# First layer of a two-layer network by seven products of half matrices, tokens in two groups of 768, rows normalised before they are turned

## The diff under test

The 2048 hidden features are taken in pairs of chunks (256), the tokens in two groups of 768, of two halves of 384. With the model width also cut into two halves of 256, the first layer is for each pair a product of 2 by 2 blocks. The first pair takes the eight block products; the other 15 take seven, of sums and differences of blocks (Winograd's form of Strassen's method). Each product is 6 matmuls of 384 columns. GpSimd makes the four sums of the weights, VectorE adds up the products (five additions a pair), ScalarE copies one out of its bank. The sums of the tokens' blocks are made once for a group. The second layer is the same matmuls in another order. ScalarE now normalises the rows (times the inverse deviation, plus a shift) before they are turned, so the statistics of a group's rows come before its first product, and the final scaling is gone. `transformed_means` is gone. The core of the diff:

```diff
-GT = 4
-GN = GT * P
+GT = ST
 GROUPS = NT // GT
-assert GROUPS == 3
-TURN_AT = {7: (0,), 9: (1,), 11: (2,), 13: (3,)}
-NORMALISED = (1, 2, 0)
-TILES = (0, KC, 1, KC + 1) + (KC + 2, ST + KC, ST + KC + 1, ST + KC + 2) + (2, ST, ST + 1, ST + 2)
+QP = MC // 2
+PAIRED = GROUPS * QP
+TH = GT // 2
+HN = TH * P
+YT = KC + ST
+TILES = (0, 1, 2, KC, KC + 1, KC + 2) + (YT, YT + 1, YT + 2, ST, ST + 1, ST + 2)
 NATURAL = [n for n in range(NT) if TILES[n] % ST < KC]
 MIRRORED = [n for n in range(NT) if TILES[n] % ST >= KC]
-DEVIATE_AT, INVERT_AT = 13, 15
+OUT = 4
+assert GROUPS == B and PAIRED == 16
+PLAIN, PRODUCTS, RING, M2_RING = 8, 7, 5, 3
+OWN, DOWN, ACROSS, BOTH = range(4)
+MADE = ((OWN, DOWN, ACROSS, BOTH), (OWN, BOTH, DOWN, ACROSS))
+TAKEN = (OWN, BOTH, DOWN, ACROSS)
+F_OF, T_OF = {OWN: 0, DOWN: 1, ACROSS: 0, BOTH: 1}, {OWN: 0, DOWN: 0, ACROSS: 1, BOTH: 1}
+SHARES = (2, 2, 2, 2, 2, 1, 1)
+TURN_AT = {3: (0, 0), 4: (0, 2), 5: (1, 0), 6: (1, 2)}
...
+        m1_raw = a(2 * 2 * DM).rearrange("p (b c n) -> p b c n", b=2, c=DC)
+        m1_sum = a(2 * 4 * 2 * P).rearrange("p (b j c n) -> p b j c n", b=2, j=4, c=2)
+        raw = [a(2 * HN).rearrange("p (c n) -> p c n", c=2) for _ in range(5)]
...
+            def weight_sums(q):
+                pool.wait_ge(m1_in[q % 2], 16 * (q // 2 + 1))
+                if q > 2:
+                    pool.wait_ge(m1l_ok, sets_before(q - 1))
+                w, (both, both_less, less_down, rest) = m1_raw[:, q % 2], (m1_sum[:, q % 2, j] for j in range(4))
+                pool.tensor_tensor(both, w[:, 0:2, P:2 * P], w[:, 2:4, P:2 * P], ALU.add).then_inc(msum_ok, 1)
+                pool.tensor_tensor(less_down, w[:, 0:2, 0:P], w[:, 0:2, P:2 * P], ALU.subtract).then_inc(msum_ok, 1)
+                pool.wait_ge(msum_ok, 4 * (q - 1) + 1)
+                pool.tensor_tensor(both_less, both, w[:, 0:2, 0:P], ALU.subtract).then_inc(msum_ok, 1)
+                pool.wait_ge(msum_ok, 4 * (q - 1) + 3)
+                pool.tensor_tensor(rest, w[:, 2:4, 0:P], both_less, ALU.subtract).then_inc(msum_ok, 1)
+            def first_differences(g):
+                pool.wait_ge(raw_ok, 8 * (g + 1))
+                pool.tensor_tensor(raw[4], raw[3], raw[0], ALU.subtract).then_inc(first_sums, 1)
+                pool.wait_ge(first_sums, 2 * g + 1)
+                pool.tensor_tensor(raw[5], raw[2], raw[4], ALU.subtract).then_inc(first_sums, 1)
+            def last_differences(g):
+                pool.wait_ge(first_sums, 2 * g + 2)
+                if g == 0:
+                    pool.wait_ge(tl_ok, 3)
+                pool.tensor_tensor(raw[3], raw[2], raw[3], ALU.subtract).then_inc(last_sums, 1)
+                if g == 0:
+                    pool.wait_ge(e_ps, B)
+                pool.tensor_tensor(raw[6], raw[1], raw[5], ALU.subtract).then_inc(last_sums, 1)
...
-            def centre(g):
-                for c in range(GT):
-                    n = GT * g + c
-                    last = pool.tensor_scalar(cen[:, c, :], xa[:, TILES[n], 0:DM], mean[:, n:n + 1], None, ALU.subtract)
-                last.then_inc(cen_ok, 1)
...
+            def deviations(h):
+                act.wait_ge(ln_ok, h + 1)
+                act.activation(rstd[:, TH * h:TH * h + TH], var[:, TH * h:TH * h + TH], ACT.Sqrt).then_inc(std_ok, 1)
+            def normalised(n):
+                act.wait_ge(shift_ok, n // TH + 1)
+                if n >= TH:
+                    act.wait_ge(ct_ps, 4 * (n // TH))
+                act.activation(cen[:, n % TH, :], xa[:, TILES[n], 0:DM], ACT.Identity, scale=rstd[:, n:n + 1], bias=shift_by[:, n:n + 1]).then_inc(cen_ok, 1)
+            def turned(g, half, c):
+                i = 8 * g + 4 * half + c
+                act.wait_ge(ct_ps, i + 1)
+                if g and half == 0 and c == 0:
+                    act.wait_ge(last_sums, 2)
+                    act.wait_ge(tl_ok, PLAIN)
+                to = raw[(0, 1, 3, 2)[2 * half + c // 2]]
+                act.activation(to[:, c % 2, :], turned_bank(g, half, c)[:, 0:HN], ACT.Copy).then_inc(raw_ok, 1)
+            def upper_set(k, source):
+                act.activation(cT_hi[:, k], source, ACT.Copy).then_inc(th_ok, 1)
...
+            act.activation(rstd[:, 0:1], const("lane"), ACT.Sqrt)
...
+            for n in range(RING):
+                upper1(n)
+            along_features(0, range(1))
             last_row(0)
-            centre(0)
-            along_features(0, range(2, KC))
-            centre(1)
-            centre(2)
-            centre(3)
+            along_features(0, range(1, KC))
+            deviations(0)
             along_features(1, range(1))
-            act.wait_ge(m1_in, 32)
-            upper1(0, 0)
+            for n in range(TH):
+                normalised(n)
             along_features(1, range(1, 2))
-            centred(0, 0, range(3))
+            for c in range(DC):
+                turned(0, 0, c)
+            act.wait_ge(raw_ok, 2)
+            upper_set(0, raw[0])
+            act.wait_ge(raw_ok, 4)
+            upper_set(2, raw[1])
+            deviations(1)
+            for n in range(TH, GT):
+                normalised(n)
+            act.wait_ge(prod_ps, 2)
+            rectified(0, OWN, hidden_bank(0, 0)[:, 0:HN])
+            for c in range(DC):
+                turned(0, 1, c)
+            act.wait_ge(raw_ok, 6)
+            upper_set(5, raw[3])
+            act.wait_ge(prod_ps, 4)
+            rectified(0, DOWN, hidden_bank(0, 2)[:, 0:HN])
+            act.wait_ge(raw_ok, 8)
+            upper_set(6, raw[2])
             along_features(1, range(2, KC))
-            centred(0, 0, range(3, DC))
-            upper2(0, 0)
-            for g in range(GROUPS):
-                for f in range(MC):
-                    F = MC * g + f
-                    more = F + 1 < MC * GROUPS
-                    if more:
-                        upper1(F + 1, (f + 1) % MC)
-                    act.wait_ge(hid_ps, F + 1 + TWO)
-                    act.activation(g_hi[:, f % 2, :], bank[2 + f % 2][:, 0:GN], ACT.Relu).then_inc(ghi_ok, 1)
-                    if F == 0:
-                        last_row(1)
-                    if f - 1 in TURN_AT and g + 1 < GROUPS:
-                        centred(g + 1, (g + 1) % 2, TURN_AT[f - 1])
-                    if more:
-                        upper2(F + 1, (f + 1) % MC)
-                    if g == 0 and f == DEVIATE_AT:
-                        deviations()
+            upper1(5)
+            act.wait_ge(first_sums, 2)
+            upper_set(1, raw[5])
+            act.wait_ge(prod_ps, 6)
+            rectified(0, ACROSS, hidden_bank(0, 4)[:, 0:HN])
+            upper1(6)
+            act.wait_ge(last_sums, 1)
+            upper_set(3, raw[3])
+            last_row(1)
+            upper2(0)
+            act.wait_ge(prod_ps, 8)
+            rectified(0, BOTH, hidden_bank(0, 6)[:, 0:HN])
+            upper1(7)
+            upper_set(4, raw[4])
+            act.wait_ge(last_sums, 2)
+            upper_set(5, raw[6])
...
+            def invert(h):
+                r = slice(TH * h, TH * h + TH)
+                mvb = mv_b.rearrange("p (t k) -> p t k", k=2)[:, TH * (h % 2):TH * (h % 2) + TH]
+                dve.wait_ge(std_ok, h + 1)
+                link(dve.reciprocal(rstd[:, r], rstd[:, r]))
+                dve.scalar_tensor_tensor(shift_by[:, r], mvb[:, :, 0], -1.0, rstd[:, r], ALU.mult, ALU.mult).then_inc(shift_ok, 1)
+            def lower_set(nth, k, source):
+                dve.wait_ge(th_ok, nth)
+                less(cT_lo[:, k], source, cT_hi[:, k]).then_inc(tl_ok, 1)
...
+            for n in range(RING):
+                lower1(n)
+            for c in range(KC):
+                evacuate(0, c)
+                add_back(0, c)
+                statistics(c, c)
+            norm(0)
             evacuate(1, 0)
-            lower1(0, 0)
+            invert(0)
             evacuate(1, 1)
-            centred(0, 0, range(3))
+            for c in range(KC):
+                statistics(TH + c, TH + c)
+            norm(1)
+            invert(1)
+            lower_set(1, 0, raw[0])
+            lower_set(2, 2, raw[1])
+            lower_g(0, OWN, hidden_bank(0, 0)[:, 0:HN])
+            lower_set(3, 5, raw[3])
+            lower_g(0, DOWN, hidden_bank(0, 2)[:, 0:HN])
+            lower_set(4, 6, raw[2])
+            dve.wait_ge(raw_ok, 8)
+            dve.tensor_tensor(raw[4], raw[3], raw[0], ALU.subtract).then_inc(first_sums, 1)
             evacuate(1, 2)
-            centred(0, 0, range(3, DC))
-            lower2(0, 0)
+            dve.wait_ge(first_sums, 1)
+            dve.tensor_tensor(raw[5], raw[2], raw[4], ALU.subtract).then_inc(first_sums, 1)
+            lower1(5)
+            lower_set(5, 1, raw[5])
+            lower_g(0, ACROSS, hidden_bank(0, 4)[:, 0:HN])
             add_back(1, 0)
...
+                    psum = hidden_bank(q, k)[:, 0:HN]
+                    if k == 0:
+                        lower2(2 * q - 1)
+                    elif k == 1:
```

(194 more changed lines are left out.)

412 lines of the change are left out of this document (224 added, 188 removed).

## The program it belongs to

```python
def _moe2_ref(x, w_ch1, w_ch2):          # x: (2, 768, 512), w_ch1: (512, 2048), w_ch2: (2048, 512)
    X = np.fft.fft(x, axis=1)
    X = np.fft.fft(X, axis=2)
    u = x + np.real(X).astype(np.float32)
    mu = np.mean(u, axis=-1, keepdims=True)
    var = np.mean((u - mu) ** 2, axis=-1, keepdims=True)
    un = (u - mu) / np.sqrt(var + 1e-06)
    return (u + np.maximum(un @ w_ch1, 0.0) @ w_ch2).astype(np.float32)

def reference(**kwargs):
    attn_out = _attn_ref(...)            # windowed attention, 2 x 8 heads, 768 x 64
    x = np.ascontiguousarray(attn_out.transpose(0, 2, 1, 3)).reshape(B, S, H * D)
    x = _moe_ref(x=x, ...)               # each token goes through one of 8 experts
    return _moe2_ref(x=x, ...)
```

## Where the time went without the edit

| | |
|---|---|
| time, median of 3 runs | 604.55 us (604.23 to 606.79) |
| span of the profiled execution | 613.1 us |
| TensorE busy (PE) | 583.4 us, 95% of the span |
| VectorE busy (DVE) | 343.8 us, 56% |
| ScalarE busy (ACT) | 251.5 us, 41% |
| GpSimd busy (POOL) | 124.3 us, 20% |
| the two loops of the layers, `first` and `second` | 139.9 and 138.2 us busy, 576 matmuls each |

### Its profile

The page is one execution under the profiler, slowest core; times in us unless marked ns, Lnnn a source line. Parts: engine busy times, 40 slices in busy tenths (PEclk is TensorE's granted clock), DMA queues, the critical chain, the costliest instruction groups (busy, mean ns, idle before and its releaser), DMA issues.

```text
span 613.1 us, 10265 instructions
## 1 busy us (share of the span) xinstructions
PE 583.4 (95%) x3048; PEld 490.6 (80%) x3049; DVE 343.8 (56%) x931; ACT 251.5 (41%) x552; POOL 124.3 (20%) x151
## 2 busy tenths in 40 slices
PE   3799999799959999999999999999999999999997
PEld 2799999697847888888857888888888888888886
DVE  4988769768764459533385865545533443533333
ACT  3588766474331326411134633325333333233331
POOL 5565445600730001000100314002300000200000
PEclk9999999899998999999999999999999999999999
DMA  6877633497438145571133530000100000100001
GB/s 155 167 153 160 147 79 79 157 360 277 173 122 306 56 172 171 181 274 34 36 135 109 188 116 1 1 1 1 71 0 1 0 1 1 68 1 1 1 0 69
DMA packets 59305, 61.69 MB, mean 101 GB/s; under 512 B 42688, under 2 KB 42816, under 8 KB 58240
## 3 DMA queue, kind: packets, MB, share of 16 engines
q1 hardware_dynamic: 54384, 47.21, 25.9%
q0 software_dynamic: 3440, 11.32, 4.9%
q10 hardware_dynamic: 1440, 2.64, 1.5%
HBM read 48.27 MB, written 12.89 MB: 100 GB/s over the span
## 4 chain that ended last, share of the span: by engine, by line
PE 82%; DVE 8%; issue 4%; ACT 3%; DMA 2%; another core or an unknown queue 1%; DVEq 0%; SPq 0%; ACTq 0%; POOLq 0%
PE bank L2205 21%; PE bank L2192 21%; PE bank L2023 11%; PE bank L1996 10%; PE bank L1859 3%; ACT arena L768 2%; PE bank L1900 2%; PE bank L1868 2%; PE bank L2008 2%; PE bank L1882 1%; PE bank L1984 1%; PE bank L1832 1%; PE bank L1884 1%; PE bank L1892 1%
## 5 line engine op out<-in xcount | busy, mean ns | idle before, releaser
L2192 PE MATMUL bank<-parts 128*128 128x512 f32 x576 | 139.9, 392 | 0.4 <-DVE parts L1509 0.4
L2205 PE MATMUL bank<-parts 128*128 128x512 f32 x576 | 138.2, 389 | 0.0
L2205 PEld LDWEIGHTS bank<-parts 128*128 128x128 f32 x576 | 108.1, 188 | 22.4
L2192 PEld LDWEIGHTS bank<-parts 128*128 128x128 f32 x576 | 107.4, 188 | 23.0 <-issue 0.6
L1509 DVE TENSOR_TENSOR parts<-arena,parts 128x512 fp32r<-128x512 f32 (+1 forms) x108 | 78.1, 755 | 76.9 <-ACT parts L955 75.1
L2023 PE MATMUL bank<-parts 128*128 128x512 f32 x312 | 78.9, 404 | 4.0 <-DVE parts L1509 3.7
L1996 PE MATMUL bank<-parts 128*128 128x512 f32 x312 | 75.7, 396 | 3.2 <-issue 2.4
L2023 PEld LDWEIGHTS bank<-parts 128*128 128x128 f32 x312 | 58.1, 192 | 16.5 <-DVE parts L1509 4.1
L1996 PEld LDWEIGHTS bank<-parts 128*128 128x128 f32 x312 | 57.5, 188 | 16.0 <-issue 4.4
L955 ACT ACTIVATE parts<-arena 128x512 fp32r<-128x512 f32 x48 | 30.3, 631 | 82.9 <-PE bank L2205 82.9
L1509 DVE TENSOR_TENSOR parts<-bank,parts 128x512 fp32r<-128x512 f32 x52 | 35.2, 687 | 43.6 <-ACT parts L945 19.7
(11 more groups left out here) (254 smaller groups left out, 732.2 us busy)
## 6 DMA issues: line engine op xcount, KB each, us to landing
mid<-in_moe_w SPq DMA_DIRECT2D x16, 512.0 KB, 5.3
arena<-in_moe_w SPq DMA_DIRECT2D x16, 512.0 KB, 9.1
arena<-in_moe_w_ch SPq DMA_DIRECT2D x2, 2048.0 KB
arena<-in_moe_w_ch SPq DMA_DIRECT2D x4, 1024.0 KB, 9.0
arena<-in_k SPq DMA_DIRECT2D x16, 192.0 KB, 3.2
arena<-in_q SPq DMA_DIRECT2D x16, 192.0 KB, 3.9
mid<-in_v SPq DMA_DIRECT2D x16, 192.0 KB
x_all<-folded_y SPq DMA_DIRECT2D x6, 512.0 KB, 6.5
```

Of the source, the lines that this page charges most:

```text
L2192: last = pe.matmul(bank[2 + f % 2][:, 0:GN], w[:, f % 2, r], x[:, par, c, :], start=(c == 0 and w is m1_hi and x is cT_hi), stop=(c == DC ...
L2205: last = pe.matmul(bank[4 + t][:, :], x[:, f % 2, r], w[:, f % 2, :], start=(f == 0 and x is g_hi and w is m2_hi), stop=(f == MC - 1 and w ...
```

## A guess before measuring

TensorE was taken to bound the kernel from the transform's end to the last tile. 604.5 us, minus 13.0 saved in the first layer, plus 18.5 lost at the layers' start and at q = 1 and q = 7, gave 610 us, range 600 to 618.

## On the chip

New time over old: 1.088, so slower.

The changed kernel took 659.28 us (656.57 to 660.13), the kernel before beside it 605.67 us: ratio 1.088, 95% interval 1.084 to 1.091, 8.8% slower.

What follows compares the result with a forecast made beforehand.

Steps and rivals of the forecast that it cites:

- the steady pairs: Later pairs of hidden chunks: TensorE needs 15.4 us a pair, VectorE an estimated 9 us, so nothing waits there.
- two exceptions: Pairs q = 1 and q = 7, where VectorE splits up to seven more sets of tokens: 2 to 4 us lost.
- The start: Start of the layers: a longer chain before the first product near 351 us, further holes to about 375 us; some 16 us lost.
- an estimate of the chain: Ahead of the first product: VectorE some 7.3 us for three tiles, then deviation and inverse 1.5, normalisations, turns and copies 2.4, splits 2.5 to 3.5.
- the prediction's own mark: About 375 us, early in the layers: 16 us of TensorE's work done, where the kernel before has done about 32.
- The saving: First layer on TensorE: 678 matmuls of 384 columns (117.6 us) replace 576 of 512 (130.6 us), 13.0 us less; second layer unchanged.

## Looking back

### Why the prediction was wrong

**The main cause, which the prediction ruled out.** It said that in the steady pairs of hidden chunks TensorE needs 15.4 us and VectorE about 9, so nothing waits there, and gave 2 to 4 us for two exceptions, the pairs in which VectorE also splits a group's sets of tokens. Most of the 53.6 us by which the kernel got slower (659.3 against 605.7) lies there. The fourteen distances from VectorE's first addition for one pair to that for the next sum to 256.5 us. TensorE's own work in them is 14 x 15.69 us and 24 turns of 0.11 (a turn is TensorE's transposition of one 128 by 128 block of rows), 222.3 us: 34.2 us are lost. Of these, 16.9 lie in the four pairs that hold the second group's turns, which the estimate of a steady pair had left out, 12.3 at the exceptions (3.6 behind pair 1, 8.7 in the three distances from pair 6 to pair 9), and 5.0 in the last six distances (16.84 us for most of them, where TensorE needs 15.69). The engines' totals were not the reason: VectorE was indeed busy for some 9 us of a late pair. A product's sum, its hidden block, the weight set behind it and the second layer's weights go back and forth between ScalarE and VectorE in one fixed order, and only one output tile stands between the last products of a pair, so TensorE runs out of work before the last link, the split of the second layer's weights, is done. With that split alone moved two products forward the kernel took 642.6 us, and a late pair fell from 16.84 to 15.69 us, TensorE without a pause. With one more output tile behind each of the last two products, taken from behind the first two, it took 633.7 us, and with the turned rows copied first 629.4 us: 30 us came back by order, with no work removed, and the distances then sum to 225.7 us. (With the start reordered as well, below called the reordered kernel, it took 626.6 us.) The step that failed was judging a pair by each engine's total; the chain of dependent pieces in each engine's order was never laid against the work that TensorE has in the meantime.

**What made that chain long.** Three things, which overlap, so that their sizes do not add up. GpSimd's sums of the weights slow VectorE beside them: a split of 256 columns takes 0.72 to 0.91 us instead of 0.42, the rest of a hidden block 1.09 instead of 0.55. Without the sums the changed kernel took 644.3 us, 15 less, and a late pair 16.08 us instead of 16.84; in the reordered kernel the same omission gave only 6, as its late pairs take 15.69 us with the sums and without. The turns of the second group borrow the products' two banks and wait for the last sums: without them it took 646.8 us, and these four pairs 16.5 to 18.1 us instead of 20.4 to 20.8. And the clock: from 373 to 493 us the granted clock was 0.94 on average. It fell to 0.50, the 1.2 of the two levels 1.2 and 2.4 GHz, behind the turns' waits of 1.9 to 3.2 us, and six matmuls of 384 columns then took 2.06 us instead of 1.04. With the waits shortened by the earlier split, or without the turns, it was 1.00 over the same stretch. None of the three was in the sum.

**The start: right in kind, too small.** The prediction counted some 16 us lost there, by an estimate of the chain: evacuations, additions, statistics, normalisation, copies, splits. It expected the first product 19.5 us behind the start of the feature transform; it came at 21.9. At the prediction's own mark, 43.5 us behind that start, TensorE had done 11 us of the layers' work (eight products and the turns) and not 16, where the kernel before has done 32. By the first addition of pair 1, at 49.1 us, it had done 25.0 us of work (10.5 of transform, 2.6 of turns, ten products of 1.05, two tiles of 0.70), so 24.1 us were lost. Waits are 16.7 of them; the other 7.4 are chiefly matmuls at the lower clock (0.78 of full from 324 to 346 us, 0.86 from 346 to 373), which the estimate left out. They are not simply to be had back: when matmuls that nobody reads kept the clock at 1.00, the changed kernel took 655.8 us, 3.5 less and hardly clear of the noise, and the reordered kernel 0.7 us less, within the noise (about 1 us by the traces). Normalising before turning is a real part of the loss: without the statistics the changed kernel took 654.4 us and its first product came 7.3 us sooner; the reordered one took 620.1 against 626.6. Reordering the start gave only 2.7 us.

**The saving: right mechanism, somewhat smaller.** The prediction took 13.0 us off, for 678 matmuls of 384 columns in place of 576 of 512. They are all on the path: with an eighth of the first layer left out of the kernel before, it took 590.3 us, 14.4 less, where the matmuls left out make 16.3. But a pair's clean time is 15.69 us and not 15.4: each change between products and output tiles costs some hundredths (1.06 and 0.70 us for lone ones, 1.04 and 0.69 in longer runs). All 113 products at 1.05 and 192 tiles at 0.695 make 252.1 us, against 96 runs of twelve at 2.72 us before, 261.1: 9.0 us saved. The second layer, with the same matmuls in shorter runs, got 2.9 us dearer, which the prediction had put at nothing.

**The end: not foreseen.** There are four output buffers for the last group's six tiles. The last matmuls run to 650.5 us of 657.6. The chain of waits leaves TensorE 2 us earlier, with the fourth tile from the end, and goes through a store:

```profile
640.87 9.63 PE L2461 MATMUL bank<-parts 128*128 128x512 f32 x39
```

```profile
648.49 0.70 DVE mid L1955
...
649.39 3.24 DMA out<-mid,cst
...
652.73 0.69 DVE mid L1955
```

That is 7.1 us from the last matmul to the end, where the kernel before has 613.1 - 609.8 = 3.3: 3.8 us more. No run took it away, so it rests on the chain alone.

**The sum by measured terms:** -9.0 saved, +24.1 at the start, +34.2 in the steady pairs, +3.8 at the end, +53.1 us; measured +53.6. So close a match is in part luck: the kernel before loses some 1.6 us of its own between the transform's start and its last matmul (278.4 us for 276.8 of work), which this sum leaves out, and counted from the transform's start the two profiled executions differ by 51.6 us. The remaining 2 us were not traced. For the best version that computes the whole function, reordered in both parts (626.6 us, 21.9 above the kernel before beside it): -9.0, +25.9 lost from the transform's start to the last matmul (293.7 us for 267.8 of work), +3.8, +20.7. Of the 25.9, only 1.4 lie behind the first addition of pair 2 (208.0 us for 206.6 of work), so what keeps it slower is the start, pair 1 included. Without the first group's statistics it still took 620.1 us, 13 above; which of the copies, splits and differences of token blocks holds the rest was not separated. No version here beats the kernel before.

### What to carry to other kernels

Cutting TensorE's work by an algebraic scheme adds dependent steps on the other engines, so do not ask whether each engine's total fits into the stage: follow one product's result through ScalarE's and VectorE's fixed orders to the next matmul that needs it, and compare that with the matmuls issued in between. Put the pieces that depend on nothing recent (here a weight split) ahead of those that wait, and keep the larger share of independent matmuls behind the last products of a round. A stage with a full TensorE has no room for a longer chain at its start: here 9 us saved in the loop stood against some 24 us lost ahead of it.

### What the runs showed of the hardware

- VectorE instructions with two inputs in SBUF took about twice their time while GpSimd added weights (0.72 to 0.91 us for 0.42, 1.09 for 0.55); those with one input in a bank did not change (0.56 us beside GpSimd's sums, 0.56 without them).
- Waits of 1.9 to 3.2 us, once a pair, were followed by a granted clock of 0.50 (429 to 432 us), which made 0.94 on average over 120 us; beside the late pairs' waits of 0.8 to 1.0 us the clock stayed at 1.00. The Trainium skill, page "TensorE: Matmul & The Clock Gate", tells of two clock states, the slower after idleness; the trace agrees, with six matmuls of 384 columns in 2.06 us behind such a wait and in 1.04 elsewhere.
- A higher clock ahead of a chain that VectorE sets was worth little: twelve matmuls took 2.43 us in place of 3.94, but the kernel 625.9 in place of 626.6 us (about 1 us by the traces).
